# Where in a fused attention and mixture-of-experts kernel the first expert's weights are loaded and split

## The edit

The first two chunks are loaded once 13 and 15 of the 16 row reads are done, and each further chunk once the chunk two before it is split. `r_x`, `r_xT` and `r_sq` lie at the start of `work`, where `xT` and `stT` were (`r_sq` in bf16), and the load of `r_x` waits for the last scores (`pe_se`) in place of the splits. The second expert's first two loads wait for the splits that free their buffers.

```diff
         r_B = r(TILES, P, dt=BF16)
-        r_xT = r_B.rearrange("p t c -> p (t c)").bitcast(F32)[:, 0:2 * DM].rearrange("p (n c) -> p n c", c=P)
-        r_sq = r_B.rearrange("p t c -> p (t c)").bitcast(F32)[:, 2 * DM:3 * DM]
+        r_x = work[:, 0:2 * DM].rearrange("p (t c) -> p t c", t=2)
+        r_xT = work[:, 2 * DM:4 * DM].rearrange("p (n c) -> p n c", c=P)
+        r_sq = work[:, 4 * DM:4 * DM + DM // 2].bitcast(BF16)
...
-        r_x = raw[:, 1, :].rearrange("p (t c) -> p t c", t=2)
...
             sp.wait_ge(x_stored[0], STORES * (B - 1) + 16)
             sp.wait_ge(x_stored[1], STORES * (B - 1))
-            sp.wait_ge(w_ready, CHUNKS)
+            sp.wait_ge(pe_se, 2 * B)
             last = P - NS
             sp.dma_start(r_x[:, 0], x_rows[XTILES * P:(XTILES + 1) * P, :]).then_inc(st_earlier, 16)
...
-            load_early(0)
+            for n in range(2):
+                pool.wait_ge(pe_xr, 2 * B - 3 + 2 * n)
+                load_early(n)
             for n in range(CHUNKS):
-                if n + 1 < CHUNKS:
-                    pool.wait_ge(pe_xr, 2 * n + 1)
-                    wait_count(pool, w_ready, n)
-                    load_early(n + 1)
                 split_early(n)
+                if n + 2 < CHUNKS:
+                    pool.wait_ge(w_ready, n + 1)
+                    load_early(n + 2)
...
             for n in range(2):
+                pool.wait_ge(w_ready, CHUNKS - 1 + n)
                 load_early(CHUNKS + n)
```

## What the kernel has to compute

```python
scores = scale * x @ state.T;  xread = softmax(scores) @ state
scores2 = scale * state @ x.T; sread = softmax(scores2) @ x
rows = concat([xread, sread])            # (4608, 512)
logits = norm(rows) @ norm(expert_emb).T / tau
expert = argmax(logits); gate = max(softmax(logits))
h = relu(rows[mask_e] @ w1[e]); out[mask_e] = gate * (h @ w2[e])   # e = 0..7
h = out @ w_in                                                      # (4608, 2048)
result = (h * clip(h + 3, 0, 6) / 6) @ w_out
```

## The kernel as it stood

| | us |
|---|---|
| median of 3 runs | 1407.19 (1405.66 to 1408.29) |
| profiled execution, its own time | 1405.97 |
| its span | 1404.2 |
| PE busy | 1331.6 (95%) |
| DVE, ACT, POOL busy | 543.1, 301.9, 422.9 |

### Its profile

How to read it: one execution, slowest core, us unless ns; L and a number is a source line. 1 busy time by engine, 2 the same in 40 slices (tenths; PEclk the granted TensorE clock), 3 DMA queues, 4 the chain that set the end, 5 groups by cost and what they waited for, 6 DMA issues and landing times. The chain is left out here.

```text
span 1404.2 us, 20554 instructions
## 1 busy us (share of the span) xinstructions
PE 1331.6 (95%) x6719; PEld 1091.4 (78%) x6720; DVE 543.1 (39%) x990; ACT 301.9 (21%) x627; POOL 422.9 (30%) x348
## 2 busy tenths in 40 slices
PE   6883999999999999979999999999999999999996
PEld 4662788888888888858878888788787887878886
DVE  6885222212222221244444444444444344443343
ACT  4772212222221222231111111111111111111111
POOL 3330774666883427674020010200202002010010
PEclk9995999999999999989999999999999999999999
DMA  7991778724553334441010010100101001000000
GB/s 243 336 311 40 233 225 283 202 57 149 181 183 119 105 105 141 151 157 46 0 60 1 1 60 0 60 0 0 60 0 54 6 0 60 0 30 15 1 31 15
DMA packets 72926, 130.59 MB, mean 93 GB/s; under 512 B 11488, under 2 KB 32032, under 8 KB 72896
## 3 DMA queue, kind: packets, MB, share of 16 engines
q1 hardware_dynamic: 49168, 72.14, 15.8%
q0 software_dynamic: 12208, 37.08, 8.5%
q10 hardware_dynamic: 11520, 20.98, 4.8%
HBM read 91.25 MB, written 38.85 MB: 93 GB/s over the span
## 5 line engine op out<-in xcount | busy, mean ns | idle before, releaser
L845 PE MATMUL PS<-weights,operands 128*128 128x512 f32 x1632 | 396.9, 391 | 2.9 <-DVE operands L1327 2.9
L831 PE MATMUL PS<-operands,weights 128*128 128x512 f32 (+1 forms) x1728 | 395.9, 379 | 0.0
L831 PEld LDWEIGHTS PS<-operands,weights 128*128 128x128 f32 x1728 | 315.3, 189 | 61.8
L845 PEld LDWEIGHTS PS<-weights,operands 128*128 128x128 f32 x1632 | 303.5, 188 | 68.4 <-DVE operands L1327 3.6
L523 POOL DMA_INDIRECT out<-work,sorted_words x34 | 33.4, 983 | 679.1 <-ACT work L1043 671.4
L1037 ACT ACTIVATE operands<-work 128x512 fp32r<-128x512 f32 (+1 forms) x144 | 87.7, 609 | 635.7 <-DVE work L1321 635.7
L1319 DVE TENSOR_SCALAR work<-PS 128x512 f32<-128x512 f32 (+1 forms) x144 | 95.3, 662 | 313.8 <-PE PS L831 313.8
L708 PE MATMUL PS<-weights,operands 128*128 x888 | 212.3, 395 | 1.1 <-DVE operands L1281 1.1
L739 PE MATMUL PS<-weights,operands 128*128 x888 | 212.1, 394 | 0.8 <-DVE operands L1292 0.8
L708 PEld LDWEIGHTS PS<-weights,operands 128*128 128x128 f32 x888 | 164.0, 188 | 34.8 <-issue 1.3
L739 PEld LDWEIGHTS PS<-weights,operands 128*128 128x128 f32 x888 | 164.0, 188 | 34.3 <-issue 1.0
(11 more groups left out here) (163 smaller groups left out, 795.0 us busy)
## 6 DMA issues: line engine op xcount, KB each, us to landing
raw_weights<-in_w SPq DMA_DIRECT2D x24, 512.0 KB, 3.6
work<-in_w SPq DMA_DIRECT2D x24, 512.0 KB, 3.4
y_slots<-work ACTq DMA_DIRECT2D x41, 256.0 KB, 2.2
x_slots<-work SPq DMA_DIRECT2D x39, 256.0 KB, 3.7
work<-x_slots ACTq DMA_DIRECT2D x39, 256.0 KB, 2.9
work<-in_xT SPq DMA_DIRECT2D x16, 512.0 KB, 4.4
work<-in_x SPq DMA_DIRECT2D x16, 512.0 KB, 5.0
raw_weights<-in_w POOLq DMA_DIRECT2D x16, 512.0 KB, 5.2
```

Source lines behind the costliest of these rows:

```text
L831: mm = pe.matmul(PS[:, up_bank(s, f), 0:n], W[:, c0:c0 + P], y[k][:, 0:n], start=(k == 0 and y is yTh and w == W1H), stop=(k == KD - 1 and ...
L845: mm = pe.matmul(PS[:, 4 + t, :], g[f % 2][:, t * P:(t + 1) * P], W[:, c0:c0 + DM], start=(f == 0 and g is gh and w == W2H), stop=(f == 15 ...
```

## Expected

The prediction took the attention as bound by DMA transfers and the splits as hidden in the routing: -9.7 us from the attention plus 2 us for delayed transfers gave -7.7 us, so 1399.5 us, range 1395 to 1405.

## Timing with the edit

The kernel now needs 0.54% more time.

The kernel became slower: 1414.64 us (1413.76 to 1416.13) against 1407.26 us in the same comparison, a ratio of 1.0054 with a 95% interval of 1.0039 to 1.0069, or 7.4 us. The prediction was 1399.5 us with a range of 1395 to 1405. The profiled execution of after took 1414.75 us, its span 1413.0 us.

The account below looks back on a forecast made before the run.

Parts of the forecast that it names:

- The token list, forecast at 131 us: End of the routing: the list that releases the first gather, at 140.35 us before, would come at about 131 us.
- The splits are thus hidden, narrowly: Routing: eight chunks take GpSimd 35 us of 40.6 us idle, done near 128 to 130 us, before the token list.
- So the attention ends 6 x 1.6 = 9.7 us earlier: Attention: six of eight 512 KB chunks leave, each 1.6 us of transfers at 325 GB/s, so it ends 9.7 us earlier.
- 2 us for that, as an estimate: Routing: the moved loads delay its small row transfers, which sit on its chain, by 2 us; no row behind it.
- The way to slower that was named: Routing: splits at 6 us a chunk outrun the token list, gathers some 13 us late, 1411 us; chance of slower 0.03.

## Looking back

### Why the prediction was wrong

**The main cause.** The change costs 7.4 us because GpSimd's splits of the first expert's weights now run beside VectorE's work on the routing, and those of VectorE's operations that read two tensors from SBUF, or scale one there, stand still until a GpSimd operation that already runs has ended. From the last logits to the subtraction that places the experts VectorE needs 6.76 us in the kernel before and 13.31 us after, 6.55 us more on a chain in which each step waits for the one before. Slower transfers ahead of it add 2.0 us, and the attention, 1.4 us shorter, gives back a little: 7.2 us at the first gather. With the splits cut to 8 of 1024 columns, and the loads kept at nearly their pace, the stretch is 6.76 us again and the kernel takes 1406.11 us, within 0.1% of the kernel before. With the loads cut to 4 KB instead and the splits whole, the stretch stays at 13.51 us and the kernel takes 1412.55 us. With the old pacing put back and only the buffers moved it takes 1406.13 us.

**Two steps of the prediction failed.** Its sum was -9.7 us from a shorter attention, nothing for the splits, +2 us for slower transfers. The runs showed -1.4, +6.55 and +2.0 us. The token list, forecast at 131 us, thus released the first gather at 147.55 us: 8.3 us of the difference is the attention's missing gain, 6.55 us VectorE's waits, 2.0 us the transfers. The waits turned the sign: without them the kernel would have stayed at about the time of the kernel before, not at the forecast.

**"The splits are thus hidden, narrowly": the step that put a cost at nothing.** The prediction took GpSimd's 40.6 us of idle time in the routing as free and worked out that eight splits need 35 us of it. One load went out in every 4.3 to 4.6 us, as forecast; the splits began later, since the attention ended later, and were done at 134.6 us in place of 128 to 130, and GpSimd then still waited 13 us for the token list. Nothing on the routing's chain waits for a split to be done. What was missed is that its operations cost another engine time while they run.

**Why the old place did not show it.** In the attention of the kernel before, the same splits ran beside a VectorE that was busy 83% of the time (59.74 of 72 us). Its rows there, GpSimd's subtraction among them (timeline of before):

```profile
80.25 0.68 DVE L1102 CUSTOM_DVE_ANT_0 work<-PS,one 128x512 f32<-128x512 f32 x1
80.32 2.36 POOL L433 TENSOR_TENSOR weights<-raw_weights,weights 128x1024 fp32r<-128x1024 f32 x1
80.85 0.38 DVE L1146 TENSOR_REDUCE logits<-work 128x128 f32 x1
81.15 0.14 DVE L1109 TENSOR_SCALAR work<-work 128x1 f32<-128x1 f32 x1
...
81.90 0.69 DVE L1116 TENSOR_REDUCE work<-PS 128x16 f32<-128x512 f32 x1
```

None of these is longer for it: they read PSUM, reduce one tensor, or handle one element in each partition. The routing's rows that stand still read two tensors from SBUF, or scale one of 34 elements there. The attention has one such operation too, the addition to the logits in every second group (L1151). It takes 0.19 us wherever it runs clear of the splits, and once in the kernel before it met one (the same timeline):

```profile
97.37 2.37 POOL L433 TENSOR_TENSOR weights<-raw_weights,weights 128x1024 fp32r<-128x1024 f32 x1
...
99.45 0.34 DVE L1151 TENSOR_TENSOR logits<-logits,work 128x32 f32 x1
```

It took 0.34 us and ended 0.05 us behind GpSimd. So the trace before the change had the effect in a single row, and the operands of both stretches in its lines, but the prediction read only the busy times. The Trainium skill has the rule, on the page "SBUF — State Buffer", section "SBUF: two separate sides": VectorE and GpSimd share a pair of SBUF ports, which the one that starts first holds for its whole instruction while the other waits; on VectorE's side this concerns an operation with two SBUF inputs, against a GpSimd operation that reads SBUF, or one in a mode that uses two ports. That rule belonged among the rivals, and on which operations wait the trace agrees: VectorE's 0.17 us subtraction began 0.5 us after GpSimd's, took 1.93 us and ended 0.02 us behind it. Whether the scaling of 34 elements runs in such a mode, no run shows. On who goes first the trace leaves it open: two VectorE operations that begin 0.22 us ahead of GpSimd's CAST, while GpSimd issues a load, take 1.58 us in place of 0.44, and the CAST keeps its 1.05 us; one of 128x64 with two SBUF inputs that begins 0.02 us ahead of a subtraction keeps its length (0.23 us).

**"So the attention ends 6 x 1.6 = 9.7 us earlier": mis-sized about fourfold or more.** The last row read began 1.4 us earlier. The first row read differs by up to 1.7 us between profiles; from the first to the last it took 86.4 and 87.2 us in two profiles with the old pacing (one with the buffers moved) and 83.5 to 85.4 us in four with the loads moved, about 2.3 us less. The prediction took a DMA share of 1.01 as saturation and divided bytes by the rate of the stretch. But with the chunks gone the share fell to 0.92 and the rate from 325 to 287 GB/s: the engines had some time to spare, and the groups did not use it. In the kernel before, TensorE's row reads waited eleven times, 10.8 us in all between 20 and 92 us, for the load of the state; without the chunks still eight times, 8.8 us. What does bind the attention stays open. Moving 2.0 us of issue in each group off SyncE's queue left the last row read at 104.31 us; issuing the state's loads earlier removed the waits for them and brought waits for the results' store in their place, with the time at 1414.52 us.

**"2 us for that, as an estimate", for the loads in front of the routing's small transfers:** this came out, as an estimate that no row had backed, so with luck in the size. From the last row read to the copy of the last logits it took 17.91 us after and 15.88 us before: 0.9 us because the load of the state rows waits longer for a store, 1.2 us because the last four small loads land later. Cutting the chunk loads to 4 KB brought the landing back and the stretch to 16.94 us. VectorE has no part in it: its addition to the logits takes 1.39 us there in place of 0.19, but the results behind it were ready at 109.2 us, and SyncE issued their loads only at 112.27 us.

**The way to slower that was named** had the gathers 13 us late because the splits outran the token list. The direction came true by another mechanism: the splits were done 13 us ahead of the list, and the list itself was late.

### What to carry to other kernels

Idle time of GpSimd is free only if the VectorE rows beside it can run at the same time: before elementwise work goes to GpSimd, read the operands of VectorE's lines in that stretch, and count up to one whole GpSimd operation for each dependent VectorE operation with two SBUF inputs. A stretch in which VectorE mostly reads PSUM is a good place for such work, a serial chain of small SBUF operations a bad one. A DMA share near 1 does not say that removed bytes come back as time; a stretch in which some of these bytes are missing, or a run without them, does.

### What the runs showed of the hardware

- The wait goes by what is left of GpSimd's operation and not by the size of VectorE's: one of 128x8 elements (0.17 us alone) took 1.93 us and one of 128x272 (0.44 us alone) 2.47 us, ending 0.02 and 0.29 us behind a GpSimd subtraction of 2.4 us. Behind a CAST of 1.05 us one of 128x272 took 1.58 us. During such subtractions a TENSOR_REDUCE of 128x272 from SBUF stayed at 0.42 us and a COPY from PSUM at 0.17 us.
- GpSimd hardly pays in turn: its subtraction takes 2.41 to 2.43 us where VectorE waits for it in the routing of the changed kernel, and 2.35 to 2.37 us in the attention of the kernel before. Its CASTs take 1.05 us in both.
- Eleven memsets of 8 columns in a row, 1.73 to 1.78 us in all, did not lengthen VectorE's rows beside them: 0.44 us with two SBUF inputs and 0.18 us for the scaling of 34 elements, as before. Each is short, and a memset reads nothing from SBUF; which of the two spares VectorE, no run shows.
- Loads of 512 KB slow small transfers beside them. The load that waits for the store of the results came 3.0 to 3.1 us behind it with no such load near (two runs), 3.8 to 4.7 us with one issued some 2 us ahead of the store (five runs), 6.7 us with several close together. Four loads of 8 KB landed 1.2 us behind their issue without them (three runs), 2.3 to 2.9 us with one every 3 to 5 us (four runs), 4.1 us with several close together.
